# The last score level with 32-key array tiles, copied as rectangles by ScalarE

## The diff under test

In the last level (size 32, one block per group) the array tile takes only the first 32 keys of a group, so its result is 32 partitions high. ScalarE copies the four results of a unit (two heads, two groups) as whole rectangles into the scores, where VectorE wrote two masked selections of 128 partitions. A semaphore of its own, `corner_copied`, frees the banks and lets `y` start.

```diff
@@ -360,9 +360,9 @@
         f_loaded, q_loaded, k_loaded = (semaphores(n, NHALF) for n in ("f_loaded", "q_loaded", "k_loaded"))
         v_loaded, qn_loaded, kn_loaded = semaphore("v_loaded"), semaphores("qn_loaded", 2), semaphores("kn_loaded", 2)
         diag_mult, diag_sum = semaphore("diag_mult"), semaphore("diag_sum")
-        f_sigmoid, k_prepared, qk_scaled, f_product, level_done, selected, diag_set, state_step = (
+        f_sigmoid, k_prepared, qk_scaled, f_product, level_done, selected, diag_set, corner_copied, state_step = (
             semaphores(n, NHALF) for n in ("f_sigmoid", "k_prepared", "qk_scaled", "f_product", "level_done", "selected",
-                                           "diag_set", "state_step"))
+                                           "diag_set", "corner_copied", "state_step"))
         k_turned, kT_copied, update_done, u_copied, y_state_done, y_done, y_copied, y_landed = (
             semaphores(n, NHALF) for n in ("k_turned", "kT_copied", "update_done", "u_copied", "y_state_done", "y_done",
                                            "y_copied", "y_landed"))
@@ -399,7 +399,7 @@
             return NL * t + li + 1
 
         def selected_value(t, li, a):
-            return 2 * NL * t + 2 * li + a + 1
+            return 2 * (NL - 1) * t + 2 * li + a + 1
 
         def starts_batch(t, gi):
             return (NG * t + gi) % BATCH == 0
@@ -455,6 +455,8 @@
             i = rest[-1]
             if what == "level":
                 p0, _, li, a = rest
+                if li == NL - 1:
+                    return corner_copied[lane(p0)], 4 * t + 2 * a + 2
                 return selected[lane(p0)], selected_value(t, li, a)
             h = rest[0]
             if what == "turn_k":
@@ -707,6 +709,16 @@
                     for h in range(p0 // NP, p1 // NP):
                         w.wait_ge(f_loaded[h], 16 * (t + 1))
                     eng.activation(f, f, ACT.Sigmoid).then_inc(f_sigmoid[lane(p0)], 1)
+                elif what == "level" and index[-1] == NL - 1:
+                    t, p0, p1, li = index
+                    ln, size = lane(p0), LEVELS[li]
+                    w.wait_ge(level_done[ln], level_value(t, li))
+                    w.wait_ge(selected[ln], selected_value(t, li - 1, 1))
+                    for a in range(2):
+                        bank = banks[bank_of["level", t, p0, p1, li, a]][:, :].rearrange("p (g i) -> p g i", i=size)
+                        for b in range(2):
+                            keys, groups = slice(64 * b, 64 * b + size), slice(p0 * NC, p1 * NC)
+                            eng.copy(scores[keys, groups, a, size:2 * size], bank[keys, groups, :]).then_inc(corner_copied[ln], 1)
                 elif what == "turn_k":
                     t, h = index
                     if (t, h) != (0, 0):
@@ -857,7 +869,8 @@
                 elif what == "level":
                     t, p0, p1, li = index
                     scale(t, p0, p1, 2 * LEVELS[li])
-                    select(t, p0, p1, li)
+                    if li < NL - 1:
+                        select(t, p0, p1, li)
                 elif what == "diag_sum":
                     t, c = index
                     w.wait_ge(diag_mult, NC * t + c + 1)
@@ -964,6 +977,7 @@
                 size, ln = LEVELS[li], lane(p0)
                 K, right = k_of(t), halves(q_of(t), 0, PAIRS, 2 * size)[:, :, 1, :]
                 m = HALF // (2 * size)
+                keys = size if m == 1 else HALF
                 if li:
                     w.wait_ge(qk_scaled[ln], scaled_value(t, size))
                 else:
@@ -977,8 +991,8 @@
                         for a, b in TILES:
                             rows, gi = slice(64 * a, 64 * a + D), 2 * c + b
                             block = (pair * NG + gi) * m
-                            out = two[a][64 * b:64 * b + 64, at:at + HALF // 2].rearrange("p (m i) -> p m i", i=size)
-                            made = eng.matmul(out, K[rows, pair, gi * HALF:(gi + 1) * HALF], right[rows, block:block + m, :],
+                            out = two[a][64 * b:64 * b + keys, at:at + HALF // 2].rearrange("p (m i) -> p m i", i=size)
+                            made = eng.matmul(out, K[rows, pair, gi * HALF:gi * HALF + keys], right[rows, block:block + m, :],
                                               start=True, stop=True)
                 made.then_inc(level_done[ln], 1)
 
@@ -1030,7 +1044,8 @@
                                               start=(a, b) not in started, stop=False, skip_group_check=True)
                             started.add((a, b))
                 made.then_inc(y_state_done[h], 1)
-                w.wait_ge(selected[ln], selected_value(t, NL - 1, 1))
+                w.wait_ge(selected[ln], selected_value(t, NL - 2, 1))
+                w.wait_ge(corner_copied[ln], 4 * t + 4)
                 w.wait_ge(diag_set[ln], t + 1)
                 w.wait_ge(y_state_done[h], t + 1)
                 for pair in range(NP):
```

## The computation

```python
f = 1.0 / (1.0 + np.exp(-f_logit))
for t in range(S):
    state = f[:, :, t, :, None] * state + np.einsum('bhd,bhe->bhde', k[:, :, t], v[:, :, t])
    y[:, :, t] = np.einsum('bhd,bhde->bhe', q[:, :, t], state)
# x is y as [3072 tokens, 384]; p = domain_probs / sum
for e in range(4):
    out += p[:, e:e + 1] * (np.maximum(x @ w1[e], 0.0) @ w2[e])        # 384 -> 1024 -> 384
# then, with x = out:  ((x @ m2w1) * (x @ m2w2)) @ w3 @ w_out
```

## Baseline

| what | value |
|---|---|
| median of 3 runs | 1338.89 us (1337.52 to 1341.27) |
| the profiled execution's own time | 1341.59 us |
| its span | 1339.8 us |
| TensorE (PE) busy | 1278.8 us, 95% |
| TensorE weight loads (PEld) busy | 1039.8 us, 78% |
| VectorE (DVE) busy | 538.4 us, 40% |
| ScalarE (ACT) busy | 335.0 us, 25% |
| GpSimd (POOL) busy | 291.0 us, 22% |
| mean granted TensorE clock | 0.983 |
| chain that ended last, by engine | PE 88%, DVE 7%, issue 2% |

### Profiler output for the unedited kernel

How to read it: one execution, slowest core, us unless ns; L and a number is a source line. 1 busy time by engine, 2 the same in 40 slices (tenths; PEclk the granted TensorE clock), 3 DMA queues, 4 the chain that set the end, 5 groups by cost and what they waited for, 6 DMA issues and landing times.

```text
span 1339.8 us, 26208 instructions
## 1 busy us (share of the span) xinstructions
PE 1278.8 (95%) x11824; PEld 1039.8 (78%) x11824; DVE 538.4 (40%) x731; ACT 335.0 (25%) x555; POOL 291.0 (22%) x219
## 2 busy tenths in 40 slices
PE   5979899899899899999999999999999999999999
PEld 4657777778678787888888888888888888888887
DVE  4646667365365475422232222322222222222222
ACT  1132313213313223212311232122212222222221
POOL 2214024035035134000311241124314401001000
PEclk9989999899899999999999999999999999999999
DMA  9855534534535224211422252224322210110100
GB/s 295 221 153 156 143 105 147 170 104 126 172 134 185 85 104 151 80 55 56 172 80 79 79 173 79 79 93 159 126 79 94 71 40 8 47 48 1 47 24 24
DMA packets 60527, 142.17 MB, mean 106 GB/s; under 512 B 6080, under 2 KB 30784, under 8 KB 60416
## 3 DMA queue, kind: packets, MB, share of 16 engines
q1 hardware_dynamic: 60416, 140.50, 32.7%
HBM read 108.97 MB, written 29.93 MB: 104 GB/s over the span
## 4 chain that ended last, share of the span: by engine, by line
PE 88%; DVE 7%; issue 2%; DMA 1%; ACT 1%; SPq 0%; POOL 0%; DVEq 0%; ACTq 0%
PE hps L958 12%; PE acc L958 12%; PE hps L959 11%; PE hps L960 11%; PE acc L960 11%; PE acc L959 11%; PE ring L981 5%; PE acc L1053 3%; PE ring L959 2%; PE ring L958 2%; PE ring L960 2%; DVE faded L844 1%; DVE states L847 1%; DMA w_sb<-w3T 1%; DVE scores L828 1%
## 5 line engine op out<-in xcount | busy, mean ns | idle before, releaser
L958 PE MATMUL hps<-x_hi,w_half_hi 128*128 128x512 f32 x720 | 288.0, 400 | 16.2 <-DVE h_lo L918 15.3
L918 DVE SCALAR_TENSOR_TENSOR h_lo<-hps,h_hi 128x512 fp32r<-128x512 f32 x192 | 132.3, 691 | 400.2 <-ACT h_hi L782 400.2
L959 PE MATMUL hps<-x_lo,w_half_hi 128*128 128x512 f32 x720 | 284.1, 395 | 0.0
L960 PE MATMUL hps<-x_hi,w_half_lo 128*128 128x512 f32 x720 | 283.8, 394 | 0.0
L782 ACT ACTIVATE h_hi<-hps 128x512 fp32r<-128x512 f32 x192 | 114.9, 599 | 593.5 <-PE hps L960 593.2
L958 PE MATMUL acc<-h_hi,w_half_hi 128*128 128x512 f32 x576 | 229.5, 398 | 8.0 <-DVE weighted L944 6.1
L960 PE MATMUL acc<-h_hi,w_half_lo 128*128 128x512 f32 x576 | 226.0, 392 | 0.9 <-issue 0.9
L959 PE MATMUL acc<-h_lo,w_half_hi 128*128 128x512 f32 x576 | 226.0, 392 | 0.0
L677 POOL TENSOR_TENSOR w_half_lo<-raw,w_half_hi 128x768 fp32r<-128x768 f32 x72 | 133.2, 1854 | 199.7 <-ACT w_half_hi L774 199.7
L958 PEld LDWEIGHTS hps<-x_hi,w_half_hi 128*128 128x128 f32 x720 | 137.6, 191 | 48.8 <-DVE h_lo L918 17.0
L960 PEld LDWEIGHTS hps<-x_hi,w_half_lo 128*128 128x128 f32 x720 | 137.4, 191 | 29.4
(11 more groups left out here) (81 smaller groups left out, 1264.1 us busy)
## 6 DMA issues: line engine op xcount, KB each, us to landing
raw<-w SPq DMA_DIRECT2D x32, 768.0 KB, 6.9
x_dram<-x SPq DMA_DIRECT2D x24, 768.0 KB, 4.1
x_raw<-y_dram SPq DMA_DIRECT2D x22, 768.0 KB, 7.3
fqk<-att_in SPq DMA_DIRECT2D x36, 448.0 KB, 8.2
x<-x_dram SPq DMA_DIRECT2D x18, 768.0 KB, 6.4
p_bc<-probs_dram SPq DMA_DIRECT2D x24, 256.0 KB, 5.8
v_sb<-v_in SPq DMA_DIRECT2D x6, 768.0 KB, 12.2
qn_sb<-qn_in SPq DMA_DIRECT2D x24, 192.0 KB, 3.4
```

What stands on the lines that cost most here:

```text
L918: eng.scalar_tensor_tensor(lo[:, :], hps[s % 2][:, :], 0.0, hi[:, :].bitcast(F32), ALU.max, ALU.subtract).then_inc(h_lo_done, 1)
L958: eng.matmul(bank, l_hi, r_hi, start=start, stop=False)
L959: eng.matmul(bank, l_hi, r_lo, start=False, stop=False)
L960: return eng.matmul(bank, l_lo, r_hi, start=False, stop=stop)
```

## Expected

The prediction took TensorE, busy 95% of the span, to bound the kernel. From 1338.9 us it took 1.5 us for narrower weight loads and 1 us for VectorE's relief, ScalarE's copies cancelling: 1336.4 us, range 1329.5 to 1342.

## On the chip

About level: a run takes 0.40% less time than it did.

Over 20 runs each, the kernel takes 1335.35 us in the median (1330.98 to 1341.19) against 1341.29 us before (1337.38 to 1346.85). The ratio is 0.9960, with a 95% interval of 0.9945 to 0.9974: 3.5 to 7.4 us less.

What follows compares the result with a forecast made beforehand.

Steps and rivals of the forecast that it cites:

- Only TensorE's own time and its waits count.: Whole kernel: TensorE is busy 95% of the span, so only TensorE time saved and TensorE waits shortened count.
- If that takes about a tenth off, it is worth 1.5 us; a quarter would be 3.5 us.: Last level's matmuls on TensorE, 13.7 us in all: loaded weights half as wide save 1.5 us, or 3.5 us.
- VectorE's relief gives back 1 us.: VectorE loses two selections per unit, some 8 us, mostly off the path; its earlier finish may give back 1 us.
- expected carrier: TensorE's waits that an earlier VectorE may shorten, by 1 us in all.
- The arguments that neither of these waits hangs on the last level's selections: Selection waits (6.2 us) belong to banks of earlier levels; h_lo waits (15.3 us in four) fit the serial state updates.
- ScalarE's copies delay h_hi, and the missing selections make up for it.: After the last level: four copies, about 2.1 us, delay h_hi about a microsecond; h_lo had waited for selections, so this cancels.
- The sum.: Whole kernel's time: 1338.9 us, less 1.5 for TensorE and 1 for VectorE's relief, gives 1336.4 us.
- the way to about 1343 us: ScalarE, waiting in order then copying, holds back h_hi and the next expert product, 1 us for each of six tiles.
- The chances.: Whole kernel's time: faster by over 0.3% 0.31, within 0.3% 0.58, slower by over 0.3% 0.11.

## Looking back

### Why the prediction was right in direction and too small in its main term

The main cause of the measured outcome is TensorE time. The last level's matmuls load 32 weight columns instead of 64, and the block of a full unit (all four head pairs) shrank from 1.99 to 1.22 us, that of a half unit from 1.07 to 0.68 us, 4.6 us over the kernel. With that edit alone the kernel took 1337.63 us against 1340.86 us, ratio 0.9977 (0.9956 to 0.9999); with ScalarE's copies alone and the wide tile kept it took 1339.60 us, ratio 0.9993 (0.9974 to 1.0013). Brought to the same granted clock, 0.984, the narrow tile is worth 3.2 us, the copies 1.0 us and the whole change 3.7 us.

- **Only TensorE's own time and its waits count.** Right. ScalarE gained 14.7 us of work and VectorE lost 6.4 us of it, and with the tile kept wide the end moved by 1.3 us in the medians and 1.0 us at equal clock, which the runs barely tell from zero.
- **"If that takes about a tenth off, it is worth 1.5 us; a quarter would be 3.5 us."** This is the step that failed in size. The prediction put the last level at 13.7 us, twelve half units of 1.14 us, and took a tenth off without a reason for the tenth. From the start of each block to what follows it, the blocks add up to 12.1 us, and they lost 4.6 us, 39% in a full unit and 36% in a half unit: three times the 1.5 us of the sum, and more than the quarter that it named as well. The profile held the hint: for a half unit the weight loads covered 1.02 of 1.14 us, which fits matmuls hidden behind the loads and not loads behind the matmuls. Two runs bore it out. With 48 keys the block took 1.57 us, on the way from 1.22 to 1.99 us; with 64 keys and half the queries streamed it took 1.98 us, no less than with all. The Trainium skill, on its page "TensorE: Matmul & The Clock Gate", section "LDWEIGHTS (loading the stationary operand)", says that a weight load's time goes with the number of columns and not with the contraction rows. These blocks agree in direction on the columns, and no run here varied the rows; but half the columns left 61% of the time and not 50%: some 0.4 us of a full unit's block stays if the three points are drawn on to zero columns.
- **VectorE's relief gives back 1 us.** The copies alone measured 1.3 us less in the medians, inside their noise. Most of the expected carrier, shorter waits, is not seen: TensorE's waits for h_lo were 15.3 us in four before and after, and those for the selections went from 6.2 to 8.4 us in the two profiled executions. The arguments that neither of these waits hangs on the last level's selections held. What can be seen is 0.4 us from the sixth tile's last level to the end of the span (830.36 against 829.95 us with the copies alone, 829.34 against 828.94 us on top of the narrow tile, all at full clock), where TensorE's wait for VectorE's `weighted` fell from 0.95 to 0.56 us, a wait that the prediction did not name.
- **ScalarE's copies delay h_hi, and the missing selections make up for it.** Right. The prediction put the copies at 2.1 us and the delay of h_hi at about 1 us. The four copies took 2.40 us, and h_hi started as they ended, 0.88 us after its product; still h_lo started 4.4 us behind the start of the last level's block, where it had been 5.6 us. So the way to about 1343 us, an expert product held back in each tile, did not happen in the unit looked at, and the whole kernel became faster.
- **The sum.** It took 2.5 us off. The measured difference is 5.9 us in the medians, 3.5 to 7.4 us by the interval. In the runs on one chip, of which every clock is known, the whole change was 4.4 us faster in the medians and 3.7 us at equal clock; its runs had a higher mean clock, worth 1.6 us at 0.92 us for 0.001. The share of the clock in the 5.9 us is not known. The sum also started from 1338.9 us, the median of three runs; over 20 runs the kernel before took 1341.29 us. The two misses go opposite ways, so it is luck that the predicted 1336.4 us lies within 1.1 us of the measured 1335.35 us.
- **The chances.** The prediction held a change within 0.3% for the likeliest, at 0.58, and gave 0.31 to more. The ratio of 0.9960 is 0.4% faster, with an interval from 0.26% to 0.55%, so the less likely case came, if narrowly.

What stays open is whether the change itself raises the granted clock. Its 12 runs on the chip of the experiments had 0.9849 in the mean, the 29 of before 0.9831; but a kernel with 32 keys in all six levels, which frees more of TensorE, had only 0.9795. Open too is why the narrow tile is worth 3.2 us at equal clock where its blocks save 4.6 us. The blocks of the last four tiles save 4 x 0.77 = 3.1 us of it, and with all six levels narrowed none of the saving of the first two tiles arrived; that the same holds for the last level alone was not shown.

### What to carry to other kernels

Where many small matmuls each load their own weights and the load rows cover nearly the whole block, price the block by the loaded columns and not by the streamed ones: give the operand with fewer needed columns to the weight side, and cut columns that nothing reads. This was seen with 16 to 32 streamed columns. Do not multiply the saving up: narrowing all six levels (which leaves entries of the lower levels out) shortens six times as many blocks, which would be 28 us, and brought 11.3 us, since part of the saving became waiting and part went with a lower clock. Compare single profiled executions only with their granted clocks beside them; here 4.6 to 6.8 of 10.6 us between two of them was clock. Better still, compare stretches that have the same clock in both.

### What the runs showed of the hardware that was not expected

- In blocks of 128 records spread over four array tiles, streaming 16 columns in place of 32 changed nothing (1.98 against 1.99 us), while loading 32, 48 or 64 weight columns gave 1.22, 1.57 and 1.99 us. The loads' own records span 1.96 us of the block at 64 columns and 1.18 us at 32.
- ScalarE's copy of 32 partitions x 512 elements from PSUM takes as long as one of 128 partitions: 0.58 us in the mean for 32x512 and for 48x512, 0.59 us for 112x512 and for 128x512, all in the profile after. Fewer partitions made it no cheaper, while 32x256 took 0.36 us.
- The granted clock varies between executions of one kernel, from 0.980 to 0.988 in the 20 runs after, and the time with it: about 0.9 to 1.1 us for each 0.001 in the sets of 12 to 29 runs but one, the narrow tile alone, where it was 1.3.
- A lower clock in the middle of the kernel reached the end almost in full. Two executions of the same kernel took 200.91 us at 0.97 and 206.47 us at 0.94 for the same stretch, from the fourth tile's last level to the sixth's: 5.6 us more, where 0.03 of the stretch is 6.2 us.
